# Probabilities scaled by their row's inverse on ScalarE from chunk 1 on, in place of outputs scaled through TensorE

**Profile.** How to read it: one execution, slowest core, us unless ns; L and a number is a source line. 1 busy time by engine, 2 the same in 40 slices (tenths; PEclk the granted TensorE clock), 3 DMA queues, 4 the chain that set the end, 5 groups by cost and what they waited for, 6 DMA issues and landing times.

```text
span 553.5 us, 9215 instructions
## 1 busy us (share of the span) xinstructions
PE 530.0 (96%) x3228; PEld 522.8 (94%) x3228; DVE 282.9 (51%) x515; ACT 344.3 (62%) x726; POOL 347.6 (63%) x285
## 2 busy tenths in 40 slices
PE   1878899999999999999999999999999999999997
PEld 1777899999999999999999999999999999999997
DVE  5788865643368953446653337883234440067400
ACT  3899887755477856557774557775455653366531
POOL 5998989769637646645654654444454665656662
PEclk9999999999999999999999999999999999999999
DMA  8776655656455355344343333333434343444440
GB/s 319 212 222 189 168 185 140 187 186 184 128 155 182 120 167 165 109 131 135 118 125 123 118 110 102 117 117 116 123 98 123 124 134 124 133 115 133 134 143 28
DMA packets 45788, 79.50 MB, mean 144 GB/s; under 512 B 6832, under 2 KB 14384, under 8 KB 45744
## 3 DMA queue, kind: packets, MB, share of 16 engines
q1 hardware_dynamic: 44016, 76.57, 45.5%
q10 hardware_dynamic: 1728, 2.36, 1.2%
HBM read 63.57 MB, written 2.36 MB: 119 GB/s over the span
## 4 chain that ended last, share of the span: by engine, by line
PE 87%; ACT 3%; POOL 3%; DVE 2%; DMA 2%; issue 2%; SPq 0%; ACTq 0%; DVEq 0%
PE banks L1032 68%; PE banks L962 5%; PE banks L998 4%; PE banks L942 3%; PE banks L948 3%; PE banks L991 2%; ACT prob L521 2%; POOL w_lo L403 1%; PE banks L973 1%; DVE neg_max L698 1%; DMA k_raw<-k 1%; DMA w_raw<-w 1%; PE banks L1010 1%; POOL k_raw L358 1%; PE banks L1000 0%
## 5 line engine op out<-in xcount | busy, mean ns | idle before, releaser
L403 POOL TENSOR_TENSOR w_lo<-w_raw,w_hi 128x512 fp32r<-128x512 f32 x192 | 247.2, 1290 | 187.9 <-ACT w_hi L564 187.6
L564 ACT CAST w_hi<-w_raw 128x512 fp32r<-128x512 f32 x189 | 117.7, 624 | 47.1 <-PE banks L1032 42.0
L1032 PE MATMUL banks<-x_lo,w_hi 128*128 128x384 f32 x384 | 129.5, 337 | 0.5 <-DVE g_lo L787 0.5
L1032 PE MATMUL banks<-g_lo,w_hi 128*128 128x384 f32 x384 | 128.9, 336 | 0.0
L1032 PE MATMUL banks<-x_hi,w_lo 128*128 128x384 f32 x384 | 128.6, 335 | 0.0
L1032 PE MATMUL banks<-g_hi,w_lo 128*128 128x384 f32 x384 | 128.5, 335 | 0.0
L1032 PE MATMUL banks<-x_hi,w_hi 128*128 128x384 f32 x384 | 128.4, 334 | 0.0
L1032 PE MATMUL banks<-g_hi,w_hi 128*128 128x384 f32 x384 | 128.4, 334 | 0.0
L698 DVE TENSOR_REDUCE neg_max<-banks 128x1 f32<-128x576 f32 x72 | 54.2, 753 | 63.9 <-PE banks L948 63.1
L576 ACT ACTIVATE act_buf<-banks 128x384 f32<-128x384 f32 x96 | 47.4, 494 | 54.7 <-PE banks L1032 54.2
L1032 PEld LDWEIGHTS banks<-x_lo,w_hi 128*128 128x128 f32 x384 | 72.1, 188 | 1.9 <-issue 1.0
(11 more groups left out here) (83 smaller groups left out, 670.4 us busy)
## 6 DMA issues: line engine op xcount, KB each, us to landing
w_raw<-w SPq DMA_DIRECT2D x192, 256.0 KB, 2.7
q_raw<-q SPq DMA_DIRECT2D x11, 384.0 KB, 4.5
q_one<-q_raw SPq DMA_DIRECT2D x44, 96.0 KB, 2.5
k_raw<-k SPq DMA_DIRECT2D x7, 576.0 KB, 4.8
k_st<-k_raw SPq DMA_DIRECT2D x28, 144.0 KB, 2.5
v_raw<-v SPq DMA_DIRECT2D x8, 320.0 KB, 3.9
out<-act_buf ACTq DMA_DIRECT2D x12, 192.0 KB, 2.8
k_both<-k_st SPq DMA_DIRECT2D x15, 144.0 KB, 2.9
```

What stands on the lines that cost most here:

```text
L403: nc.gpsimd.tensor_tensor(w_st[LO][:, slot, :], w_raw[:, slot, :], w_st[HI][:, slot, :].bitcast(F32), ALU.subtract).then_inc(w_lo_done, 1)
L564: nc.scalar.copy(w_st[HI][:, slot, :], w_raw[:, slot, :]).then_inc(w_hi_done, 1)
L1032: last = nc.tensor.matmul(dst, w_st[wp][:, slot, m * P:(m + 1) * P], src[xp][:, tile, :], start=start and n == 0, stop=stop and n == 2)
```

**Timings so far.**

| what | value |
|---|---|
| time, median of 3 runs | 555.92 us (555.57 to 557.42) |
| the profiled execution's own time | 555.34 us |
| its span | 553.5 us |
| TensorE matmul busy | 530.0 us (96%), 3228 instructions |
| TensorE weight load busy | 522.8 us (94%) |
| VectorE busy | 282.9 us (51%) |
| ScalarE busy | 344.3 us (62%) |
| GpSimd busy | 347.6 us (63%) |
| granted TensorE clock | 1.00 |
| TensorE's share of the chain that ended last | 87% |

**Computes.**

```python
scores = scale * np.matmul(q_rot, k_rot.transpose(0, 1, 3, 2))
scores = scores - np.max(scores, axis=-1, keepdims=True)
attn = np.exp(scores)
attn = attn / (np.sum(attn, axis=-1, keepdims=True) + 1e-09)
attn_out = np.matmul(attn, v)                 # 2 batches, 8 heads, 576 tokens, 64 per head
x = attn_out.transpose(0, 2, 1, 3).reshape(1152, 512)
h = x @ w_in                                  # 512 -> 2048
x = (h * (1.0 / (1.0 + np.exp(-h)))) @ w_out  # 2048 -> 512
h = x @ w_in2
out = np.where(h > 0.0, h, np.exp(np.minimum(h, 0.0)) - 1.0) @ w_out2
```

**Change tried.** From chunk 1 on the probabilities of each tile are divided before they are transposed. VectorE adds the two parts of a tile's row sum and takes the reciprocal (`invert_tile`); ScalarE multiplies the tile of 128x576 by it (`scale_tile`) in the slot behind the exponential. Adding, inverting, widening, transposing and multiplying by pairs stays for the pairs 0 to 3 of chunk 0 and is gone for the pairs 4 to 11. At the start of chunks 1 and 2 the third unit's first tile of the inputs now stands ahead of the tiles that read the last pair of heads.

```diff
+            def scale_tile(n):
+                act.wait_ge(exp_done, n + 1)
+                act.wait_ge(tile_inverted, n - H * QN + 1)
+                nc.scalar.mul(prob[:, n % 3, :], prob[:, n % 3, :], tile_inv[:, 0:1]).then_inc(scaled, 1)
...
             def output_hi(p):
-                act.wait_ge(out_scaled, p + 1)
+                if p < 4:
+                    act.wait_ge(out_scaled, p + 1)
+                else:
+                    act.wait_ge(out_added, 2 * p + 2)
...
                 evict_a(n - 1)
                 evict_b(n - 2)
+                if n == 1:
+                    scale_tile(H * QN)
+                if beside and j and tile_at(i, j - 1) is not None and QN * i + tile_at(i, j - 1) + 1 < STEPS:
+                    scale_tile(QN * i + tile_at(i, j - 1) + 1)
...
                 if j == 2 and not first:
-                    if i % 2 == 0:
-                        widen_sums(p - 1)
                     copy_out_lo(i - 1)
                 if i % H == H - 1 and j == 7:
-                    widen_sums(p)
                     copy_out_lo(i)
...
+            def invert_tile(n):
+                i, t, m = n // QN, n % QN, n - H * QN
+                dve.wait_ge(exp_done, n + 1)
+                nc.vector.tensor_reduce(tile_sum[:, :], row_sum[:, i // 2 % 2, t, i % 2, :], AXES.X, ALU.add) \
+                    .then_inc(sum_done, 1)
+                dve.wait_ge(sum_done, m + 1)
+                if m:
+                    dve.wait_ge(scaled, m)
+                nc.vector.reciprocal(tile_inv[:, :], tile_sum[:, :]).then_inc(tile_inverted, 1)
...
                     probs_lo(QN * i + tile)
                     if tile == 2:
                         end_lo(i)
+                if tile is not None and QN * i + tile + 1 < STEPS:
+                    invert_tile(QN * i + tile + 1)
...
-                    if i % 2 == 0 and j == 6:
-                        scale_outputs(p - 1)
...
             def transpose_tile(n):
                 i, t = n // QN, n % QN
-                pe.wait_ge(exp_done, n + 1)
+                if n < H * QN:
+                    pe.wait_ge(exp_done, n + 1)
+                else:
+                    pe.wait_ge(scaled, n - H * QN + 1)
...
                 else:
-                    hidden_unit(start, range(1))
-                    spread_sums(ahead // 2 - 1)
-                    hidden_unit(start, range(1, KT - 1))
+                    hidden_unit(start, range(KT - 1))
                     hidden_unit(start + 1, range(KT - 1))
+                    hidden_unit(start + 2, range(1))
...
-                        if j == 6 and i % 2 == 0 and u >= 8:
-                            spread_sums(i // 2 - 1)
...
+                    elif u == 2:
+                        hidden_unit(start + u, range(1, KT))
```

More of the change, by code:

```diff
@@ L73, in build @@
         inv_wide = sb("inv_wide", [P, QN, 2, D])
+        tile_sum = sb("tile_sum", [P, 1])
+        tile_inv = sb("tile_inv", [P, 1])
         head_out = [sb(f"head_out{n}", [P, CT]) for n in range(2)]
@@ L98, in inv_rows @@
         def inv_rows(p):
-            return banks[:, 4 if p % 4 == 3 else PV_BANK, 0:CT]
+            return banks[:, 4 if p == 3 else PV_BANK, 0:CT]
         def scores(n):
@@ L182, in build @@
         eps_done, inv_done, inv_wide_done, row_done = sem("eps_done"), sem("inv_done"), sem("inv_wide_done"), sem("row_done")
+        sum_done, tile_inverted, scaled = sem("sum_done"), sem("tile_inverted"), sem("scaled")
         pv_done = sem("pv_done")
@@ L518, in exp_tile @@
                     act.wait_ge(end_transposed, n - 2)
-                if t == 0 and i % 2 == 0 and i >= 4:
+                if t == 0 and i % 2 == 0 and 4 <= i < 12:
                     act.wait_ge(eps_done, i // 2 - 1)
@@ L872, in _ @@
                         add_outputs(i - 1)
-                    scale_outputs(p - 1)
+                        scale_outputs(p - 1)
                     output_lo(p - 1)
+                    if n == 0:
+                        invert_tile(H * QN)
                 if tile == -1:
@@ L894, in _ @@
                         .then_inc(both_zero, 1)
[L895 to L899, removed]
+                if i % H == H - 1 and j == 7:
+                    add_outputs(i)
                 if not first:
-                    if i % 2 == 0 and j == 1:
-                        invert_sums(p - 1)
                     if j == (3 if i % H == H - 1 else 4):
                         add_outputs(i - 1)
-                    if i % 2 == 0 and j == 6:
-                        scale_outputs(p - 1)
                     if i % H in (3, 5, 7) and j == 1:
@@ L958, in transpose_tile @@
                     pe.wait_ge(pt_lo_done, n - 1 if n < H * QN else n)
-                if n in (H * QN, 2 * H * QN):
+                if n == H * QN:
                     pe.wait_ge(out_scaled, i // 2)
@@ L981, in value_products @@
                     pe.wait_ge(v_lo_done, i // 2 + 1)
-                if i % 2:
+                if i % 2 or i > H:
                     pe.wait_ge(out_added, i)
@@ L1004, in spread_sums @@
                 pe.wait_ge(inv_wide_done, p + 1)
-                if p % 4 == 3:
+                if p == 3:
                     pe.wait_ge(pt_lo_done, QN * 2 * (p + 1))
```

**Estimate beforehand.** TensorE was taken to set the time from the first layer units to the end of attention. Transposes 2.7 us plus borders 0.3 us, less 0.4 us for late banks or weights, net 2.6 us: 553.3 us, range 552.2 to 555.2.

**After the run.** About level: a run takes 0.36% less time than it did.

The changed kernel takes 553.75 us (median of 11 runs, 552.87 to 554.92) against 555.62 us for the kernel before (11 runs, 555.21 to 557.42). The ratio is 0.9964 with a 95% interval of 0.9956 to 0.9971, so 1.6 to 2.4 us were gained. The time lies in the forecast range; the forecast gain was 2.6 us.

What follows compares the result with a forecast made beforehand.

Steps and rivals of the forecast that it cites:

- the main term: On TensorE, the transposes for pairs 4 to 11 go: 0.34 us for a set, 2.7 us for eight.
- the loss in chunk 0's first units: 0.4 us taken off for a bank or weight that comes late, most likely in chunk 0's first units.
- the gain at the start of chunk 2: TensorE waits some 0.2 us less for the last pair's low part; 0.3 us for both chunk borders.
- ScalarE's added load: 48 multiplications, 32 us, less 4 us of widenings; ScalarE reaches 24 of 34 us, not full.
- The strongest case against the forecast: At each of 48 multiplications the low part misses its bank's release, 0.1 us each: 558 us; slower given 0.07.

**Why the prediction was nearly right.**

The time was foreseen at 553.3 us in a range of 552.2 to 555.2 and is 553.75 us. The direction and the main term held; of the gain of 2.6 us, 1.9 came. Two smaller terms were mis-sized: the loss in chunk 0's first units and the gain at the start of chunk 2. That the total still came near is partly luck: 0.4 to 0.5 us were gained elsewhere, for which I had no term, and the kernel before, put at 555.92 us when I wrote, is 555.62 us over 11 runs. A unit below is twelve products of the layers; each chunk has 64, counted from 0 through all three.

**The main cause: eight sets of three transposes are gone from TensorE, which sets the time.** I took 0.34 us for a set from two neighbouring starts, 2.7 us for eight. With these 24 transposes alone put back into the changed kernel it took 556.24 us in place of 553.75, 2.5 us more. Five of the six sets in the middle of a chunk each gave 0.33 us in the trace. The sixth, at unit 38, gave nearly nothing: right behind it two waits of 0.26 and 0.21 us appeared at 171 and 173 us. They stayed when the later multiplications were left out and are absent with the transposes back, so they come from TensorE being early for what it next needs. That was a bank: each wait ended 0.11 us behind VectorE's low part of a unit's activations (at 171.13 and 173.37 us), which frees one, and VectorE had worked without a listed idle time since before 168 us.

**The step that failed: 0.4 us taken off for late banks and weights in chunk 0's first units.** The place was right and the size was not. From the first unit to the seventeenth the kernel before took 45.0 us and the changed one 46.1 to 46.7 us, a loss of 1.1 to 1.7 us. With the six multiplications of the first pair beside the layers left out, the stretch took 44.8 us. With ScalarE still making them but TensorE not waiting for them it took 45.3 us. So late banks, all I had thought of, are 0.6 us, in units 4 to 8 (11.19 against 10.61 us). Another 0.8 to 1.3 us, in units 12 to 16 (11.30 to 11.93 against 10.60 us), is a wait on a dependency that I had put no term to: the transposes now wait for exponential, sum, reciprocal and multiplication, and ScalarE makes the multiplication only a slot later. In the middle of a chunk that chain has room. Near 100 us a weight's data land late, the weight copy holds up the exponential behind it, and TensorE waited 0.8 to 1.4 us for the multiplied tile in four profiles (0.3 us in a fifth, the one with the transposes put back). It waited 0.5 and 0.4 us for two earlier tiles as well, but with these waits taken away TensorE only waited that much longer for the next bank. The weight's data were as late before the change (the copy waited 1.39 us for them); what is new is how much stands between them and TensorE. Against the kernel before, 0.3 us of units 0 to 12 stay lost even without the six multiplications (34.2 against 33.9 us): a wait of 0.46 us for the low part of chunk 0's last pair stood there in place of the one for the first product. Why is open. These shares are read from one profile of each kernel; the medians of whole runs fell by 0.5 us without the six multiplications and by 0.3 us without the wait for them, no more.

**The borders of the chunks.** I had the set of transposes and 0.2 us less of waiting at each, 0.5 us a border. At the start of chunk 1 that is what came: the three units took 7.80 us before and 7.28 after, and the wait of 0.29 us fell to 0.12. But it was not a sum of two independent savings: with the transposes gone and the units in the old order the border took 7.82 us, because the wait for the last pair's low part grew from 0.29 to 0.64 us. With the new order and the transposes put back it took 7.58 us. The early tile of the third unit is what turned the saving into time. At the start of chunk 2 nothing came (9.18 us before and after). There the third unit has only nine products left when its turn comes, no attention work follows it, and the fourth unit then waited 0.83 us where two waits of 0.27 and 0.29 us had been. The timeline of a second profile of the changed kernel shows both things that it waited for:

```profile
420.37 2.57 POOL L408 TENSOR_TENSOR w_lo<-w_raw,w_hi 128x512 fp32r<-128x512 f32 x2 [2.37 <-ACT w_hi L578]
...
421.19 0.55 DVE L813 SCALAR_TENSOR_TENSOR g_lo<-banks,g_hi 128x384 fp32r<-128x384 f32 x1
...
421.85 0.19 PEld L1058 LDWEIGHTS banks<-x_lo,w_hi 128*128 128x128 f32 x1 [0.81 <-POOL w_lo L408]
```

The first of the two weights' low parts was ready at about 421.7 us (420.37 and half of 2.57), the first unit's low part, which frees the bank, at 421.74, 0.11 us ahead of the weight load. Both begin only when the first units are complete, and those wait for the last pair as before.

**ScalarE's added load.** I sized a multiplication at 0.68 us by a cast of the same shape; it takes 0.78 us, 37.4 us in all. That changed nothing outside the first units. The strongest case against the forecast, 0.1 us lost at each of the 48, did not happen: without the 42 later multiplications the kernel takes the same time behind unit 16, 438.0 against 437.9 us.

**The sum by the traces.** From the start of unit 16 to the last product the changed kernel is 2.7 to 2.8 us faster than before (440.71 against 437.89 and 438.00 us), in the 16 units ahead 1.1 to 1.7 us slower, which leaves 1.0 to 1.7; the medians say 1.9, with 1.6 to 2.4 for the interval. Of the 2.8, the transposes are 2.3 us. The other 0.4 to 0.5 us is there with the transposes put back, too: 0.2 us of it at the start of chunk 1, where the third unit's early tile may give it, and 0.5 us in small steps all over the heads, which I cannot assign, less 0.3 us at the start of chunk 2 (9.45 against 9.18 us). Unit 0 starts between 64.5 and 65.9 us with the same work ahead of it. Up to 1.0 us of that is there from the start: the first load of the keys took 4.34 to 5.38 us in the eight profiles, and TensorE's first product began at 10.76 to 11.80 us, in the same order. From there to unit 0 they differ by up to 0.9 us, and where this comes from is open. This scatter is larger than the difference between some of these kernels, and the medians of the two that leave out multiplications (553.27 and 554.58 us) can't be read without the traces.

**What to carry to other kernels.**

A microsecond taken from the engine that is busy all the time is gained if the next thing it needs is ready that much earlier; at a border where it waits for a result, removed work only lengthens the wait, and moving other work ahead of the wait is what collects it. When work is put on a half-idle engine, look at two things in the stretch where it is fullest or its inputs come late: its time, and how many instructions now stand between a result and the one who waits for it. Here the second cost more than the first. A listed wait is not yet a cost: two of the three waits for the new product vanished into the bank waits behind them. Where the start of a kernel scatters by more than the effect, compare the traces stretch by stretch from a common instruction.

**What the runs showed of the hardware.**

- The multiplication by a value per row took 780 ns for 128x576, the cast of the same size without such an operand 679 ns. This fits the Trainium skill ("ScalarE: Activation LUTs", What ACT_TABLE_LOAD costs), by which each pointer operand of 128x1 adds about 93 ns; the measured difference is 101 ns. The cast is another operation and rounds its output, so the operand is not the only thing in which they differ.
- The subtraction that makes a pair's low part from two SBUF operands, 128x384, took between 540 and 1336 ns in the same kernel; 540 ns was at 396 us, with no GpSimd operation beside it. At the start of chunk 2 in a second profile of the changed kernel it began 0.38 us into a GpSimd subtraction and ended 0.4 us behind it:

```profile
416.70 1.29 POOL L408 TENSOR_TENSOR w_lo<-w_raw,w_hi 128x512 fp32r<-128x512 f32 x1 [3.25 <-ACT w_hi L578]
417.08 1.34 DVE L773 TENSOR_TENSOR x_lo<-head_out,x_hi 128x384 fp32r<-128x384 f32 x1 [1.99 <-ACT x_hi L571]
```

The Trainium skill ("SBUF — State Buffer", SBUF: two separate sides) has VectorE's operation with two SBUF inputs and a GpSimd operation that reads SBUF exclude each other at a shared pair of ports, the later one blocked until the other ends. These rows agree with it: 1.34 us is the 0.91 us left of GpSimd's and 0.43 us of its own. So the last pair's low part comes some 0.8 us later than at 540 ns. The one at the start of chunk 1 took 1.34 us too, in the kernel before as well, where TensorE waited 0.29 us for it. No run here moved the GpSimd operation away.
- Three transposes of 128x128 between products cost TensorE 0.33 us, though the profile shows each as 270 ns long: they overlap.
